# q and k of six head pairs loaded six tokens to a partition, flipped 64 columns at a time, with a new list of stages

## The diff under test

Three things change together. Each partition of `qk_in` now holds six neighbouring tokens of one head in one piece, instead of tokens 96 apart. The tile `t` is thus every sixth token, and the copy to `qkT` puts the tokens back in order by writing with a step of six. The two heads of a tile no longer lie side by side; each is flipped by itself, the first by a transpose to partitions 0 to 63, the second by a product with the identity to partitions 64 to 127. The list of stages has the same stages (39 of `warm` in both) in a new order.

```diff
-    load_q.0 load_k.0 load_c.0 warm.1 warm.1 warm.1 warm.1 warm.1 warm.1 warm.1 warm.1 warm.1 flip_q.0 keep_q.0
-    load_q.1 pool_q.0 warm.1 warm.1 warm.1 flip_k.0 keep_k.0 load_k.1 pool_k.0 warm.1 warm.1 warm.1 score.0.0
-    load_vg.0 load_vw.0 score.0.1 mask.0.0 top_l.0.0 score_d.0 mask.0.1 exp_l.0.0 flip_q.1 top_l.0.1 top_d.0
-    keep_q.1 invert.0.0 exp_l.0.1 norm_l.0.0 warm.1 warm.1 warm.1 warm.1 flip_k.1 pool_q.1 load_k.2 keep_k.1
-    pool_v.0 pool_k.1 warm.1 warm.1 warm.1 score.1.0 load_q.2 exp_d.0 score.1.1 mask.1.0 load_c.1 top_l.1.0
-    score_d.1 invert.0.1 exp_l.1.0 load_vg.1 norm_l.0.1 flip_p.0.0 top_d.1 load_vw.1 norm_d.0 flip_p.0.1
...
+    load_q.0 warm.1 warm.1 warm.1 warm.1 load_c.0 warm.1 load_vg.0 warm.1 warm.1 load_k.0 warm.1 warm.1 warm.1
+    load_c.1 flip_q.0 warm.1 warm.1 load_q.1 keep_q.0 pool_v.0 warm.1 warm.1 flip_k.0 load_w2.0.0 load_vg.1
+    warm.1 warm.1 keep_k.0 load_k.1 warm.1 warm.1 pool_k.0 flip_q.1 pool_q.0 score.0.0 load_q.2 pool_v.1
+    score.0.1 mask.0.0 score_d.0 top_l.0.0 keep_q.1 mask.0.1 exp_l.0.0 top_l.0.1 flip_k.1 pool_q.1 load_vg.2
+    load_w2.0.1 top_d.0 exp_l.0.1 load_vw.0 warm.1 warm.1 keep_k.1 warm.1 warm.1 warm.1 pool_k.1 warm.1 exp_d.0
+    warm.1 warm.1 invert.0.0 load_k.2 flip_cw warm.1 norm_l.0.0 round_w2.0.0 warm.1 invert.0.1 score_d.1
+    norm_l.0.1 round_w2.0.1 flip_p.0.0 norm_d.0 flip_p.0.1 keep_p0.0 keep_p1.0 flip_pd.0 score.1.0 keep_pd.0
...
-    q_v = q.rearrange("b (c two) (t p) d -> (b c) two p t d", two=2, p=QT)
-    k_v = k.rearrange("b (c two) (t p) d -> (b c) two p t d", two=2, p=QT)
+    q_v = q.rearrange("b (c two) (p t) d -> (b c) p two t d", two=2, p=QT)
+    k_v = k.rearrange("b (c two) (p t) d -> (b c) p two t d", two=2, p=QT)
...
-        qk_in = sb("qk_in", [QT, 2, NT, 2, Dh])
+        qk_in = sb("qk_in", [QT, 2, 2, NT, Dh])
...
-            return qkT[:, which, :].rearrange("p (g k) -> p g k", g=2)
+            return qkT[:, which, :].rearrange("p (q g j) -> p g j q", g=2, j=HT)
+
+        def flipped():
+            return T[:, :, 0:HS].rearrange("p g (j q) -> p g j q", j=HT)
...
-                    sp.dma_start(qk_in[:, 0, :, h, :], q_v[n][h]).then_inc(q_loaded, 16)
+                    sp.dma_start(qk_in[:, 0, h], q_v[n][:, h]).then_inc(q_loaded, 16)
...
-                    sp.dma_start(qk_in[:, 1, :, h, :], k_v[n][h]).then_inc(k_loaded, 16)
+                    sp.dma_start(qk_in[:, 1, h], k_v[n][:, h]).then_inc(k_loaded, 16)
...
-                    tile = qk_in[:, which, t].rearrange("p two d -> p (two d)")
-                    last = nc.tensor.transpose(T[:, g, QT * j:QT * j + QT], tile, ident[0:QT, 0:QT])
+                    cols = slice(QT * j, QT * j + QT)
+                    nc.tensor.transpose(T[0:Dh, g, cols], qk_in[:, which, 0, t], ident[0:QT, 0:QT])
+                    last = nc.tensor.matmul(T[Dh:P, g, cols], qk_in[:, which, 1, t], ident[0:QT, 0:QT], start=True, stop=True)
...
-                nc.scalar.copy(halves(0), T[:, :, 0:HS]).then_inc(q_kept, 1)
+                nc.scalar.copy(halves(0), flipped()).then_inc(q_kept, 1)
...
-                nc.vector.tensor_copy(halves(1), T[:, :, 0:HS]).then_inc(k_kept, 1)
+                nc.vector.tensor_copy(halves(1), flipped()).then_inc(k_kept, 1)
```

More of the change, by code:

```diff
@@ L92 @@
-    pool_v.0 pool_k.1 warm.1 warm.1 warm.1 score.1.0 load_q.2 exp_d.0 score.1.1 mask.1.0 load_c.1 top_l.1.0
-    score_d.1 invert.0.1 exp_l.1.0 load_vg.1 norm_l.0.1 flip_p.0.0 top_d.1 load_vw.1 norm_d.0 flip_p.0.1
-    keep_p0.0 keep_p1.0 mask.1.1 warm.1 warm.1 flip_pd.0 top_l.1.1 load_w1.0.0 invert.1.0 load_w1.0.1 keep_pd.0
-    norm_l.1.0 exp_d.1 warm.1 warm.1 warm.1 pooled.0 flip_q.2 pool_v.1 keep_up.0 keep_q.2 load_q.3 weigh.0.0
-    exp_l.1.1 flip_k.2 join.0.0 weigh.0.1 keep_k.2 load_k.3 score.2.0 load_vg.2 invert.1.1 load_w2.0.0
@@ L97 @@
[L97 to L151, removed]
@@ L152 @@
-    flip_p.10.0 top_d.11 norm_d.10 expand.2.0 keep_p0.10 exp_d.11 fold.9 top_l.11.0 flip_p.10.1 relu.2.0
-    contract.1.7 keep_p1.10 split.2.0 exp_l.11.0 flip_pd.10 keep_acc.1 expand.2.1 keep_pd.10 mask.11.1
-    store_acc.1 invert.11.0 flip_q.12 relu.2.1 top_l.11.1 contract.2.0 keep_q.12 split.2.1 pool_v.11 exp_l.11.1
-    flip_k.12 expand.2.2 norm_l.11.0 load_vg.12 pooled.10 load_vw.11 pool_q.12 relu.2.2 split.2.2 weigh.10.0
-    keep_k.12 contract.2.1 keep_up.10 invert.11.1 join.10.0 norm_d.11 flip_p.11.0 expand.2.3 pool_v.12
@@ L157 @@
-    contract.2.2 relu.2.3 split.2.3 pool_k.12 norm_l.11.1 weigh.10.1 score.12.0 join.10.1 load_vw.12 keep_p0.11
-    score.12.1 fold.10 score_d.12 expand.2.4 top_d.12 load_k.13 mask.12.0 exp_d.12 load_vg.13 top_l.12.0
-    flip_p.11.1 load_q.13 contract.2.3 keep_p1.11 relu.2.4 split.2.4 flip_pd.11 mask.12.1 expand.2.5 fold_d.2.0
-    keep_pd.11 pooled.11 relu.2.5 weigh.11.0 contract.2.4 keep_up.11 exp_l.12.0 join.11.0 split.2.5 top_l.12.1
-    weigh.11.1 expand.2.6 join.11.1 fold.11 flip_q.13 relu.2.6 contract.2.5 keep_q.13 load_q.14 split.2.6
@@ L162 @@
-    fold_d.2.1 flip_k.13 fold_q.2.0 expand.2.7 round_u.3.0 fold_s.2 round_u.3.1 round_u.3.2 low_u.3.0 feat.2.0.0
-    exp_l.12.1 low_u.3.1 fold_d.2.2 contract.2.6 keep_cos.2.0 relu.2.7 fold_q.2.1 feat.2.1.0 round_u.3.3
-    feat.2.2.0 keep_cos.2.1 feat.2.0.1 keep_cos.2.2 low_u.3.2 feat.2.1.1 split.2.7 keep_sin.2.0 invert.12.0
-    feat.2.2.1 keep_sin.2.1 low_u.3.3 invert.12.1 seq.2.0.0 keep_sin.2.2 keep_k.13 norm_d.12 seq.2.0.1 turn.2.0
-    expand.3.0 keep_qs.2.0 norm_l.12.0 mix.2.0 norm_l.12.1 seq.2.1.0 relu.3.0 pool_v.13 flip_p.12.0 pool_k.13
@@ L167 @@
-    seq.2.1.1 keep_p0.12 seq.2.2.0 keep_qs.2.1 mix.2.1 contract.2.7 turn.2.1 pool_q.13 flip_p.12.1 keep_acc.2
-    seq.2.2.1 keep_p1.12 flip_pd.12 keep_qs.2.2 store_acc.2 mix.2.2 seq.2.3.0 keep_pd.12 load_k.14 split.3.0
-    seq.2.3.1 load_vg.14 load_vw.13 expand.3.1 keep_qs.2.3 mix.2.3 flip_q.14 relu.3.1 score.13.0 split.3.1
-    load_q.15 score.13.1 mask.13.0 score_d.13 keep_q.14 contract.3.0 top_d.13 pool_q.14 mask.13.1 exp_d.13
-    top_l.13.0 flip_k.14 mix_p.2.2 expand.3.2 keep_k.14 load_k.15 exp_l.13.0 top_l.13.1 pooled.12 invert.13.0
@@ L172 @@
-    weigh.12.0 norm_l.13.0 score.14.0 keep_up.12 pool_v.14 relu.3.2 join.12.0 score.14.1 exp_l.13.1 mask.14.0
-    weigh.12.1 split.3.2 contract.3.1 invert.13.1 load_vg.15 join.12.1 norm_d.13 load_vw.14 flip_p.13.0
-    top_l.14.0 expand.3.3 pool_k.14 norm_l.13.1 fold.12 score_d.14 relu.3.3 exp_l.14.0 contract.3.2 top_d.14
-    split.3.3 invert.14.0 flip_p.13.1 keep_p0.13 expand.3.4 keep_p1.13 exp_d.14 flip_pd.13 contract.3.3
-    keep_pd.13 relu.3.4 split.3.4 pooled.13 weigh.13.0 pool_v.15 expand.3.5 flip_q.15 relu.3.5 mix_p.2.3
@@ L177 @@
-    contract.3.4 split.3.5 keep_q.15 mask.14.1 keep_up.13 top_l.14.1 flip_k.15 pool_q.15 join.13.0 exp_l.14.1
-    expand.3.6 keep_k.15 pool_k.15 score.15.0 norm_l.14.0 relu.3.6 score.15.1 split.3.6 mask.15.0 weigh.13.1
-    mask.15.1 contract.3.5 top_l.15.0 load_vw.15 invert.14.1 exp_l.15.0 top_l.15.1 norm_l.14.1 flip_p.14.0
-    norm_d.14 expand.3.7 keep_p0.14 round_u.4.0 round_u.4.1 invert.15.0 round_u.4.2 low_u.4.0 flip_p.14.1
-    round_u.4.3 low_u.4.1 relu.3.7 contract.3.6 low_u.4.2 exp_l.15.1 join.13.1 low_u.4.3 fold.13 score_d.15
@@ L182 @@
-    split.3.7 keep_p1.14 expand.4.0 top_d.15 exp_d.15 flip_pd.14 contract.3.7 relu.4.0 invert.15.1 keep_pd.14
-    split.4.0 pooled.14 keep_acc.3 weigh.14.0 norm_d.15 expand.4.1 keep_up.14 join.14.0 norm_l.15.0 norm_l.15.1
-    weigh.14.1 relu.4.1 flip_p.15.0 join.14.1 contract.4.0 split.4.1 fold.14 keep_p0.15 flip_p.15.1 expand.4.2
-    keep_p1.15 flip_pd.15 relu.4.2 split.4.2 contract.4.1 keep_pd.15 pooled.15 fold_d.3.0 weigh.15.0 expand.4.3
-    keep_up.15 join.15.0 weigh.15.1 relu.4.3 split.4.3 contract.4.2 join.15.1 fold.15 load_w1.1.0 load_w1.1.1
@@ L187 @@
-    expand.4.4 load_w1.1.2 load_w1.1.3 fold_d.3.1 store_acc.3 contract.4.3 relu.4.4 fold_q.3.0 fold_s.3
-    feat.3.0.0 split.4.4 feat.3.1.0 fold_d.3.2 feat.3.2.0 keep_cos.3.0 keep_cos.3.1 expand.4.5 fold_q.3.1
-    keep_cos.3.2 feat.3.0.1 turn.3.0 feat.3.1.1 add_w1.0 keep_sin.3.0 relu.4.5 feat.3.2.1 keep_sin.3.1 split.4.5
-    seq.3.0.0 keep_sin.3.2 seq.3.0.1 add_w1.1 contract.4.4 keep_qs.3.0 mix.3.0 seq.3.1.0 add_w1.2 seq.3.1.1
-    expand.4.6 keep_qs.3.1 mix.3.1 turn.3.1 seq.3.2.0 add_w1.3 seq.3.2.1 wmeans.1.0 keep_qs.3.2 relu.4.6 mix.3.2
@@ L192 @@
-    seq.3.3.0 split.4.6 mix_p.3.2 seq.3.3.1 centre_w1.1.0 contract.4.5 keep_qs.3.3 mix.3.3 expand.4.7 mix_p.3.3
-    contract.4.6 relu.4.7 load_w2.1.0 round_w.0.0 split.4.7 round_w.0.1 low_w.0.0 contract.4.7 round_w.0.2
-    low_w.0.1 low_w.0.2 wmeans.1.1 round_w.0.3 low_w.0.3 keep_acc.4 expand_w.0.0 centre_w1.1.1 store_acc.4
-    expand_w.0.1 relu_w.0.0 split_w.0.0 centre_w1.1.2 contract_w.0.0 centre_w1.1.3 relu_w.0.1 round_w1.1.0
-    split_w.0.1 low_w1.1.0 sum.0.0 expand_w.0.2 means.0.0 relu_w.0.2 contract_w.0.1 centre.0.0 split_w.0.2
@@ L197 @@
-    means.0.1 expand_w.0.3 centre.0.1 square.0 contract_w.0.2 relu_w.0.3 round_w1.1.1 split_w.0.3 sum.0.1
```

(85 more changed lines are left out.)

48 lines of the change are left out of this document (added).

## The program it belongs to

```python
# attention: 4 batches x 8 heads, 576 tokens, 64 columns a head
q_d, k_d, v_d = means over groups of 4 tokens
out_d = softmax(q_d k_d^T / 8) v_d, each row repeated 4 times
out_local = softmax(q k^T / 8, masked to |i - j| < 4) v
x = (out_d + out_local) as [4, 576, 512]
# first block
X = fft(fft(x, axis=1), axis=2);  u = x + real(X)
un = (u - mean(u)) / sqrt(var(u) + 1e-6)          # over the last axis
x = u + relu(un @ w_ch1) @ w_ch2                  # 512 -> 2048 -> 512
# second block
h = relu(x @ w_in)                                # 512 -> 1024
c = depthwise convolution of h along tokens, 3 taps
out = (h * sigmoid(c)) @ w_out                    # 1024 -> 512
```

## Baseline

| | us |
|---|---|
| median of 3 runs | 805.99 |
| lowest to highest | 803.06 to 807.35 |
| the profiled execution: its time | 805.17 |
| the profiled execution: its span | 803.0 |
| TensorE (PE) busy | 784.8 (98%) |
| TensorE weight loads (PEld) busy | 698.5 (87%) |
| VectorE (DVE) busy | 445.5 (55%) |
| ScalarE (ACT) busy | 289.1 (36%) |
| GpSimd (POOL) busy | 273.7 (34%) |

### One profiled run, no edit

One profiled execution on the slowest core, in us unless ns is written; L12 is line 12 of the kernel. 1 busy time (PEld: TensorE's weight loads), 2 busy tenths in 40 slices (PEclk: granted clock), 3 DMA queues, 4 the chain that ended last, 5 costly groups with the idle time before them and its releaser, 6 DMA issues.

```text
span 803.0 us, 14912 instructions
## 1 busy us (share of the span) xinstructions
PE 784.8 (98%) x5900; PEld 698.5 (87%) x5900; DVE 445.5 (55%) x842; ACT 289.1 (36%) x841; POOL 273.7 (34%) x363
## 2 busy tenths in 40 slices
...
GB/s 172 214 169 111 139 48 62 47 113 93 16 133 19 56 85 46 1 69 63 1 218 5 34 47 19 1 66 0 66 1 2 1 53 1 65 2 0 54 1 65
DMA packets 102765, 47.35 MB, mean 59 GB/s; under 512 B 83856, under 2 KB 93096, under 8 KB 102696
## 3 DMA queue, kind: packets, MB, share of 16 engines
...
## 4 chain that ended last, share of the span: by engine, by line
PE 76%; DVE 1%; DMA 1%; issue 0%; ACT 0%; SPq 0%; DVEq 0%
PE banks L966 17%; PE banks L945 17%; PE banks L1063 13%; PE banks L1080 12%; PE banks L923 5%; PE banks L907 4%; PE banks L866 2%; PE banks L808 1%; DMA w2braw<-in_moe_w_ch 1%; PE banks L735 1%; PE banks L768 1%; PE banks L835 1%; PE banks L792 1%; PE banks L988 0%; PE banks L754 0%; PE banks L780 0%
## 5 line engine op out<-in xcount | busy, mean ns | idle before, releaser
L1523 DVE SCALAR_TENSOR_TENSOR hw<-banks,hw 128x512 fp32r<-128x512 f32 (+1 forms) x40 | 25.5, 638 | 143.0 <-ACT hw L1207 143.0
L945 PE MATMUL banks<-unw,w1bH 128*128 128x512 f32 (+1 forms) x320 | 90.7, 368 | 0.0
L966 PE MATMUL banks<-hw,w2bH 128*128 128x512 f32 (+1 forms) x320 | 90.7, 368 | 0.0
L1207 ACT ACTIVATE hw<-banks 128x512 fp32r<-128x512 f32 (+1 forms) x40 | 22.2, 555 | 148.6 <-PE banks L945 148.5
L1063 PE MATMUL banks<-x2H,wiL 128*128 128x288 f32 x256 | 75.4, 295 | 0.0
L1063 PE MATMUL banks<-x2L,wiH 128*128 128x288 f32 x256 | 75.4, 295 | 0.0
L1063 PE MATMUL banks<-x2H,wiH 128*128 128x288 f32 x256 | 75.4, 294 | 0.0
L1885 POOL TENSOR_TENSOR accw<-accw,rstd_bc 128x512 f32<-128x512 f32 (+1 forms) x20 | 23.2, 1185 | 130.7 <-DVE accw L1540 50.4
L966 PEld LDWEIGHTS banks<-hw,w2bH 128*128 128x128 f32 x320 | 58.1, 189 | 10.1
L945 PEld LDWEIGHTS banks<-unw,w1bH 128*128 128x128 f32 x320 | 58.0, 189 | 10.1
L945 PE MATMUL banks<-unw,w1bL 128*128 128x512 f32 (+1 forms) x160 | 58.8, 368 | 0.0
(11 more groups left out here) (210 smaller groups left out, 2097.3 us busy)
## 6 DMA issues: line engine op xcount, KB each, us to landing
...
```

The lines of the kernel that those rows point to most:

```text
L945: last = nc.tensor.matmul(wide_bank(m)[:, width(k)], w[wp][:, t, P * m:P * m + P], unw[:, SLOT[t], xp, width(k)], start=(t == 0 and i == 0 ...
L966: last = nc.tensor.matmul(acc_bank(d)[:, width(k)], w[wp][:, m, P * d:P * d + P], h_wide(p)[:, m % 2, xp, width(k)], start=(m == 0 and i = ...
L1207: nc.scalar.activation(h_wide(p)[:, m % 2, 0, cols], wide_bank(m)[:, cols], ACT.Relu).then_inc(hwH_ok, 1)
L1523: nc.vector.scalar_tensor_tensor(h[:, m % 2, 1, cols], wide_bank(m)[:, cols], 0.0, h[:, m % 2, 0, cols].bitcast(F32), ALU.max, ALU.subtrac ...
```

## A guess before measuring

TensorE, busy 784.84 of 803.00 us, was taken to bound the kernel. From 806 us, flips added 4, loads took off 1.5 and the new order 6, giving about 802.5 us, in a range of 792 to 813 us.

## Timing with the edit

Slower: a run takes 4.8% more time than it did.

| | before | after |
|---|---|---|
| median of 4 runs, us | 806.02 | 845.12 |
| lowest to highest, us | 803.06 to 807.35 | 841.54 to 845.89 |
| ratio, 95% interval | | 1.0484 (1.0455 to 1.0513) |
| the profiled execution's span, us | 803.0 | 843.5 |
| TensorE busy, us | 784.8 | 831.6 |

The change made the kernel 4.8% slower, 39 us. The page of after shows where: busy shares in 40 slices of 21 us, with TensorE's granted clock in tenths.

A forecast was written before the change was run, and what follows sets the result against it.

The forecast's parts named there:

- 144 records add about 8 us: Flips of q and k on TensorE: two float32 records per new product, about 54 ns each, add about 8 us.
- halved the sum for waits: Flips in the first 60 us: part falls into TensorE's waits, so 4 of the 8 us count on the path.
- warming products: TensorE's early stretch: 13.3 us of products that only fill time, a reason part of the flips' cost falls into waits.
- The new order was to bring 6 us: List of stages: the large unknown, bringing 6 us if it closes a third of TensorE's 18.2 us of gaps.
- closes a third of the gaps: TensorE's 18.2 us of idle time: the new list of stages, if it closes a third, brings 6 us.
- The loads: q or k loads of a pair: 192 pieces instead of 1152, landing sooner than 3.1 us, gain 1 to 2 us.
- The other side: Start of kernel: pairs overlap less while the full 8 us of flips is paid, about 814 us; chance of slower 0.28.

## Looking back

### Why the prediction was wrong

**The main cause.** The prediction was 802.5 us, within 792 to 813; the kernel took 845.12 us, where the one before took 806.02. Each tile was flipped by a transpose of one head and then a product confined to 64 output columns for the other, in turn. Each such change costs TensorE time: a tile took 0.51 us at the full clock, and a set (the six tiles of one q or k) 3.04 us. With the same instructions ordered as six transposes and then six products a set took 1.72 us, and the kernel 812.08 us in one run. Against the kernel before, measured beside each, the loss fell from 39.1 to 7.2 us. So the flips in turn account for about 32 of the 39 us.

**What exactly costs.** It is the change between an instruction that uses all 128 output columns and one confined to a half. A transpose of 64 columns behaves like one of the former kind. Where it alternated with a product of 128 columns, a tile took 0.30 us and the kernel 814.68 us; where no transpose was left, but products of 128 and of 64 columns alternated, a tile took 0.70 us and the kernel 873.3 us. Products that went to the two halves in turn, all of 64 columns, took 48 ns a record. The Trainium skill has rules that fit this on its page "TensorEngine Tiling (Array Packing)": under "Key Properties", that changing the tiling mode, not merely the tile, drains the engine; under "Restrictions", that column tiling disables transpose mode for float32 input. The runs agree, with 0.51 and 0.70 us a tile in turn against 0.30 us without a change of width; the draining itself stands in no row of a trace.

**How 1.3 us a set became more than 30 us.** On the chain of waits that ended last, from 0 to 100 us in the kernel after, the flips (lines 723 and 724) hold 25.4% and 16.1%:

```profile
by line: PE banks L724 25.4%; PE banks L723 16.1%; PE banks L898 11.8%; PE banks L738 10.5%; PE banks L888 6.9%; ACT qkT L1107 5.9%; PE banks L757 4.9%; PE banks L771 4.5%; PE banks L811 3.6%; PE banks L783 2.3%; issue 1.9%; DVE probT L1389
```

That is 41.5 us, where 12 sets of 1.72 us would be 20.6: about 21 us are lost within the flips, some of them to the change of width and some to a lower clock. The stretch up to the last flips took 101 us, and 70 us with the flips grouped, so about 10 us more are lost outside them. The clock bears on both. Behind flips in turn it fell to its lower level, where a tile took 0.82 us and eight warming records 2.08 us instead of 1.16; the mean over the first 101 us was 0.80. With the same instructions grouped it stayed at 1.00. Flips in turn are not all that goes with a lower clock: with the new order alone, and with products alone, it was 0.83 in two of the first five stretches of 20 us. How the loss splits between the change of width and the clock was not measured, since no run has flips in turn at the full clock throughout.

**The step that failed: "144 records add about 8 us".** The prediction priced a record of the new products at 54 ns, scaled from score products, and then halved the sum for waits. The price of a record was about right for a run of its own kind (48 ns with products alone). What was mis-sized is the neighbourhood: the score products alternate between quarters of one shape, so they never change the width within their group, while the new pair of instructions changes it twice a tile. The flips came to hold 41.5 us of that chain, where they had kept TensorE busy for 8.6 us before: about 33 us more, not 8. Nor did warming products absorb any of it: they are fixed work in the list, and in the kernel after they grew from 13.3 to 17.0 us. That some of the flips' price falls into waits did hold once they no longer alternated: grouped, the 12 sets are about 12 us more than the 8.6 before, and yet the kernel took 812.08 us, where the new order with the old loads, flips and copies took 812.18.

**The new order was to bring 6 us.** Alone it cost 7.3 us (812.18 against 804.89, ratio 1.0088). Idle time of TensorE was 17.7 us, where it had been 18.2, so the assumption that a new order closes a third of the gaps had no support. With the new flips in turn the sign is not the same: the old order took 852.77 us in one run, the new one 845.12. One run is little to go by here, as ten runs of the new order alone spread over 9 us.

**The loads: worth nothing that can be seen.** The packets fell from 102765 to 91246, and a load landed in 2.4 us instead of 3.1. But that is not the loads alone: with these loads and products alone a load took 3.2 us, against 3.7 with the old loads in the same order. And the kernel with these loads, the step-wise copies and products alone took 813.69 us, and the new order with the old loads, flips and copies 812.18. A gain of the loads and a loss of the copies could cancel in this; neither was tried by itself.

**What was left out of the sum: the copies.** They grew from 639 and 758 ns to 1177 and 1178 ns, about 0.5 us in each of 12. With products alone no loss can be told from them, by the same two times.

**The other side.** The prediction named slower flips at the full 8 us, together with less overlap of pairs in the new order, as the way to 814 us. The kernel does take 812 to 814 us once its flips no longer alternate, but the agreement is luck: the new order with the old flips takes 812.18 us already, so the 8 us of the flips are not in it.
